# Loads of q issued from GpSimd's queue, those of k from SP's

## The diff under test

From chunk 2 on, the loads of q are issued by GpSimd's queue and no longer by SP's. They wait for the same two counters as before. GpSimd issues them all behind its three memsets and ahead of the rest of its program (the diagonal masks, then the low parts of the weights). Each load of q now has a semaphore of its own. SP's queue issues k and the pieces of w_in in the order that it had.

```diff
-        q_loaded = [sem(f"q_loaded{n}") for n in range(LOADS)]
+        q_loaded = [sem(f"q_loaded{n}") for n in range(CHUNKS)]
...
                 sp.dma_start(tiles_of(k_raw, c), k_v[:, t0:t0 + n, :])\
                     .then_inc(k_loaded[c % LOADS], 16)
-                if c >= BY_ACT:
-                    sp.dma_start(tiles_of(q_raw, c), q_v[:, t0:t0 + n, :])\
-                        .then_inc(q_loaded[c % LOADS], 16)
                 t0 += n
...
             pool.memset(diag[:, :, :], 0.0).then_inc(consts_ready, 1)
+            t0 = sum(chunk_tokens[0:BY_ACT])
+            for c, n in enumerate(chunk_tokens[BY_ACT:CHUNKS], BY_ACT):
+                if overwritten(c):
+                    pool.wait_ge(chunk_cut, overwritten(c))
+                    pool.wait_ge(squared, overwritten(c))
+                pool.dma_start(tiles_of(q_raw, c), q_v[:, t0:t0 + n, :])\
+                    .then_inc(q_loaded[c], 16)
+                t0 += n
             pool.wait_ge(consts_ready, 3)
...
-                act.wait_ge(q_loaded[c % LOADS], 16 * (c // LOADS) + 16)
+                act.wait_ge(q_loaded[c], 16)
```

## What the kernel has to compute

```python
qn = q / (norm(q, axis=tokens) + 1e-06)          # q, k, v: 1 x 6016 x 256
kn = k / (norm(k, axis=tokens) + 1e-06)
s = kn.T @ qn / tau                               # 256 x 256
a = exp(s - s.max(-1)); a /= a.sum(-1) + 1e-09
x = v @ a                                         # 6016 x 256
h = x @ w_in                                      # 256 -> 2048
x = (h * clip(h + 3, 0, 6) / 6) @ w_out           # 2048 -> 256
g = x @ w_gate                                    # 256 -> 1536
out = (silu(g) * (x @ w_val)) @ w2_out            # 1536 -> 256
```

## The kernel as it stood

| what | value |
|---|---|
| median of 3 runs | 1157.44 us (1157.13 to 1157.64) |
| profiled execution, its own time | 1157.46 us |
| its span in the trace | 1155.6 us |
| TensorE busy | 1151.8 us, 100% of the span |
| VectorE / ScalarE busy | 571.8 us / 497.6 us |
| GpSimd busy | 46.2 us |
| queue of SP (q1): packets, bytes | 57776, 32.91 MB |
| queue of ScalarE (q10): packets, bytes | 576, 0.66 MB |

### Profiler output for the unedited kernel

How to read it: one execution, slowest core, us unless ns; L and a number is a source line. 1 busy time by engine, 2 the same in 40 slices (tenths; PEclk the granted TensorE clock), 3 DMA queues, 4 the chain that set the end, 5 groups by cost and what they waited for, 6 DMA issues and landing times.

```text
span 1155.6 us, 14487 instructions
## 1 busy us (share of the span) xinstructions
PE 1151.8 (100%) x5298; PEld 968.9 (84%) x5298; DVE 571.8 (49%) x851; ACT 497.6 (43%) x824; POOL 46.2 (4%) x44
## 2 busy tenths in 40 slices
PE   9999999999999999999999999999999999999999
PEld 8888888888888888888888888888888888888998
DVE  8966345345435535535534544543553553553443
ACT  8876334334424424424433433442442442443342
POOL 0264100000000000000000000000000000000000
PEclk9999999999999999999999999999999999999999
DMA  9930000000001001001000000000100100000000
GB/s 366 331 95 1 1 19 19 1 18 18 0 0 36 0 0 36 0 0 36 0 0 18 18 0 18 18 0 0 36 0 0 32 0 0 19 1 1 19 1 14
DMA packets 58377, 33.90 MB, mean 29 GB/s; under 512 B 49008, under 2 KB 53232, under 8 KB 58352
## 3 DMA queue, kind: packets, MB, share of 16 engines
q1 hardware_dynamic: 57776, 32.91, 9.2%
q10 hardware_dynamic: 576, 0.66, 0.2%
HBM read 27.39 MB, written 6.16 MB: 29 GB/s over the span
## 4 chain that ended last, share of the span: by engine, by line
PE 100%; DVE 0%; DVEq 0%; issue 0%; POOL 0%; POOLq 0%
PE ps L995 55%; PE pair L1029 22%; PE y L1029 16%; PE ps L885 2%; PE ps L891 1%; PE ps L893 1%; PE y L1085 1%; PE pair L976 0%; PE y L976 0%; PE y L873 0%; PE pair L1085 0%; PE ps L1108 0%; PE pair L1066 0%; PE pair L1051 0%; DVE y_nat L824 0%; PE y L942 0%
## 5 line engine op out<-in xcount | busy, mean ns | idle before, releaser
L585 ACT ACTIVATE act_hi<-act_full 128x512 fp32r<-128x512 f32 (+1 forms) x336 | 209.5, 624 | 348.4 <-DVE act_full L807 204.2
L784 DVE TENSOR_TENSOR act_lo<-act_full,act_hi 128x512 fp32r<-128x512 f32 (+1 forms) x336 | 232.7, 693 | 232.5 <-ACT act_hi L585 232.5
L807 DVE TENSOR_TENSOR act_full<-factor,ps 128x512 f32<-128x512 f32 (+1 forms) x144 | 97.5, 677 | 227.5 <-PE ps L995 226.1
L795 DVE SCALAR_TENSOR_TENSOR act_full<-factor,ps 128x512 f32<-128x512 f32 (+1 forms) x192 | 129.4, 674 | 102.8 <-ACT factor L566 101.8
L566 ACT ACTIVATE factor<-ps 128x512 f32<-128x512 f32 (+1 forms) x192 | 113.2, 589 | 140.5 <-PE ps L995 140.4
L995 PE MATMUL ps<-vt_hi,eff_hi 128*128 128x512 f32 (+1 forms) x384 | 147.7, 385 | 0.0
L995 PE MATMUL ps<-vt_hi,eff_lo 128*128 128x512 f32 (+1 forms) x384 | 147.7, 385 | 0.0
L576 ACT ACTIVATE factor<-ps 128x512 f32<-128x512 f32 (+1 forms) x144 | 84.6, 588 | 142.8 <-PE ps L995 141.4
L995 PE MATMUL ps<-vt_lo,eff_hi 128*128 128x512 f32 (+1 forms) x384 | 145.7, 384 | 0.0
L1029 PE MATMUL pair<-act_hi,mid_hi 128*128 128x512 f32 (+1 forms) x378 | 145.6, 385 | 0.0
L1029 PE MATMUL pair<-act_hi,mid_lo 128*128 128x512 f32 (+1 forms) x378 | 145.6, 385 | 0.0
(11 more groups left out here) (152 smaller groups left out, 1343.9 us busy)
## 6 DMA issues: line engine op xcount, KB each, us to landing
out<-y_nat SPq DMA_DIRECT2D x45, 128.0 KB, 2.1
v_nat<-in_v SPq DMA_DIRECT2D x44, 128.0 KB, 2.5
k_raw<-in_k SPq DMA_DIRECT2D x9, 512.0 KB, 8.8
q_raw<-in_q SPq DMA_DIRECT2D x9, 512.0 KB, 9.7
win_raw<-in_moe_w_in SPq DMA_DIRECT2D x8, 256.0 KB, 10.0
mid_raw<-in_moe_w_out SPq DMA_DIRECT2D x4, 512.0 KB, 6.4
gate_raw<-in_moe_w_gate SPq DMA_DIRECT2D x2, 768.0 KB, 8.3
val_raw<-in_moe_w_val SPq DMA_DIRECT2D x2, 768.0 KB, 7.0
```

What stands on the lines that cost most here:

```text
L585: nc.scalar.activation(act_hi[:, slot, 0:w], act_full[t % 2][:, 0:w], ACT.Copy)\
L784: nc.vector.tensor_tensor(act_lo[:, slot, 0:w], act_full[t % 2][:, 0:w], act_hi[:, slot, 0:w].bitcast(F32), ALU.subtract)\
L795: nc.vector.scalar_tensor_tensor(act_full[t % 2][:, 0:w], factor[:, 0:w], 1.0, H[bank_of(b)][:, 0:w], ALU.min, ALU.mult)\
L807: nc.vector.tensor_tensor(act_full[t % 2][:, 0:w], factor[:, 0:w], H[bank_of(b + 1)][:, 0:w], ALU.mult)\
```

## A guess before measuring

The prediction took gapless TensorE to bound the first 46 us, and bandwidth to limit the loads. Queueing 2.4 us, less 0.75 given back and 0.3 of slack, made about +1.4 us: 1158.9 us, range 1157.2 to 1164.0.

## Measured

The edit hardly moved the run time (+0.23%).

| | before | after |
|---|---|---|
| median | 1157.32 us (1157.05 to 1158.28, 13 runs) | 1159.59 us (1158.99 to 1161.68, 13 runs) |
| ratio, 95% interval | | 1.0023 [1.0016, 1.003] |
| profiled execution: span | 1155.6 us | 1158.5 us |

The changed kernel is 2.27 us slower, and its runs spread over 2.7 us, where those of before spread over 1.2 us. The page of the changed kernel: TensorE is as busy as before (1152.2 us against 1151.8) in a span that is 2.9 us longer, and q now has a queue of its own, q0.

What follows compares the result with a forecast made beforehand.

Steps and rivals of the forecast that it cites:

- Nothing can be gained: First 46 us: TensorE works through 47 token tiles without a gap, so the change can gain nothing there.
- q gets ahead of k, and the path is ScalarE, then VectorE, then TensorE: Load queues: q in its own queue can be served ahead of k; lateness in ScalarE's and VectorE's chunk preparation reaches TensorE.
- The k of chunk 8 is the place: Chunk 8's k, already waited for 0.45 us: q of chunks 8 and 9, about 1 MB, go ahead, 2.4 us later.
- The slack that I read at the last chunk: Last chunk: VectorE finishes at 44.92 us, TensorE wants it at 45.24 us; 0.3 us is subtracted from the loss.
- Earlier issues give back 0.75 us: Slower DMA slices of 349 and 334 GB/s: earlier issues fill them, giving back about 0.31 MB, 0.75 us.
- a change within 0.2%: Whole kernel: time within 0.2% of before, chance 0.55, against 0.04 for faster and 0.41 for slower.
- GpSimd's work of issuing disturbs VectorE: VectorE's subtractions: 0.9 us in nine chunks, less 0.3 us slack in each, adds 5.4 us; 1164 us with the queueing.

## Review

### Why the prediction was right, and what in it was wrong

The main cause: with q in a queue of its own, the DMA engines take turns between q and k, so q of later chunks is moved ahead of a k that is wanted now. With q from chunk 6 on issued by GpSimd, q of chunks 8 and 9 landed at 21.1 and 23.2 us, ahead of the k of chunk 8 at 23.7 us; before, that k landed at 21.6 us and both of these q behind it. A late k makes ScalarE late, then VectorE, and TensorE, which had no gap in this stage, waits.

What this costs is read from when TensorE starts, and not from how long it waits: in the first two of the three profiled executions of the changed kernel its 20 opening matmuls took 3.9 us instead of 4.6, so that it came to the early chunks sooner and waited longer. It started the last four Gram matmuls at 48.10, 46.27 and 47.43 us, against 45.01 before. That is 3.1, 1.3 and 2.4 us later, in spans that are 2.9, 1.3 and 2.3 us longer.

The loss comes on two paths. With only the loads of q of chunks 2 to 5 on GpSimd's queue the kernel was 0.73 us above before (1158.24 against 1157.51; the interval of the ratio, 0.9997 to 1.0015, includes none), with only those from chunk 6 on 1.54 us (1159.05 against 1157.51, 1.0007 to 1.0025). That these add up to the 2.27 us of the whole change (1159.59 against 1157.32) shows little: each is known only to about 1 us, and the paths do not simply add, since the later of the two decides. In the second execution it was the k of chunk 8, though the early chunks had cost 0.9 us there too (by TensorE's timeline the 20 held matmuls began at 42.31 us, against 41.38 before). In the first and the third it was the early chunks: VectorE had finished the last chunk there 0.3 us before TensorE came to it.

**Nothing can be gained.** Right. In the profiled execution of before TensorE was busy without a gap in the stage, and SP's 13 saved issues bought nothing.

**q gets ahead of k, and the path is ScalarE, then VectorE, then TensorE.** Right. Between 7.0 and 9.2 us SP's queue moved 0.34 MB and GpSimd's 0.55 MB, where SP's alone had moved 0.90 MB. With q from chunk 6 on issued by GpSimd, the k of chunk 8 took 11.3 us to land; when each of these loads of q was made to wait for an earlier k, it took 8.4 us. The time was no better (1160.19 us), since q then made ScalarE wait up to 2.3 us. The Trainium skill's page "DMA: Bandwidth & Descriptors" (section "Queues, rings and completion order") says that each DMA engine goes round its queues packet by packet. The trace agrees: 159 and 170 packets in that stretch. The packets were 3.5 KB on average on the queue of q and 2.0 KB on SP's, so q got 1.6 times the bytes, which the prediction did not consider.

**The k of chunk 8 is the place.** Right in size, but not the only place. The step said that this k would come 2.4 us later. With the first loads of q back on SP, ScalarE started on it at 23.70 us instead of 21.65, 2.05 us later, and the last four Gram matmuls started 1.86 us later, which is the whole loss in that trace (1.9 us). ScalarE's wait grew only from 0.45 to 1.09 us, because ScalarE came to it late itself. In the second execution of the changed kernel ScalarE started on this k 1.45 us later, at 23.10 us, and the span was 1.3 us longer.

What the step overlooked were the early chunks, which decided the other two executions. Chunk 2 is one: its k landed at 5.9 us before and at 9.1, 6.4 and 8.1 us in the three executions of the changed kernel. In the first, TensorE started chunk 2 at 11.18 us instead of 9.64, and a slower clock then cost it another 1.5 us (last section). Chunk 5 is the other, and the tightest of the early ones: before, VectorE finished it at 13.78 + 1.22 = 15.00 us, and TensorE's first matmul on it began at 15.24 us (VectorE's timeline of the kernel before, then TensorE's, with the first matmul on chunk 2 ahead of it):

```profile
13.78 1.22 DVE L663 TENSOR_TENSOR parts<-q_raw,parts 128x1024 fp32r<-128x1024 f32 x1
```

```profile
9.64 0.40 PE L885 MATMUL ps<-parts 128*128 128x512 f32 x1
...
15.24 0.40 PE L885 MATMUL ps<-parts 128*128 128x512 f32 x1
```

The slack that I read at the last chunk is not the only one: the 0.24 us at chunk 5 was passed in the second and third executions, where TensorE started that chunk at 16.04 and 17.49 us, 0.8 and 2.25 us later. The slack at the last chunk was also smaller than the 0.3 us of the sum: TensorE started the matmuls on it at 45.01 us and not at 45.24, so it was 0.1 us.

**Earlier issues give back 0.75 us.** This term was mis-sized. Issues that SP no longer had to make were to fill two slow slices of the DMA rate in the first 7 us. In the first execution these went from 349 and 334 GB/s to 367 and 338, which is (18 + 4) GB/s x 2.25 us = 0.05 MB, or 0.12 us at 0.41 MB/us. In the second and third executions the DMA engines had moved 1.74 and 1.66 MB by 6.75 us, against 1.60 MB before: 0.14 and 0.06 MB, at most 0.35 us.

The forecast was +1.4 us, and +2.27 us was measured. Where the k of chunk 8 decided, the loss in the trace was 1.3 and 1.9 us, so that part was sized well. Where the early chunks decided, which the sum did not have, it was 2.9 and 2.3 us. Part of the closeness is luck: the gain that came out smaller and the delay of 2.4 us that came out at 2.05 and 1.45 us go against each other. I gave the greatest chance to a change within 0.2%, and the measured 0.23% lies just outside.

**GpSimd's work of issuing disturbs VectorE.** This was named as the way to 1164 us, and did not happen. GpSimd's issues took 0.53 us each, and VectorE's subtractions of 128x1024 had a median of 1.22 us, as before. Only GpSimd's diagonal masks, which now fall at 36 to 39 us, stretched two subtractions, to 1.30 us each.

A single trace nearly misled me. The profiled execution of the changed kernel showed one wait, at chunk 2, and no other, so it looked as if the opening were the whole cause. That execution (1160.31 us) was above the median, and its late chunk 2 made every later load early enough. Not settled is why the same k, that of chunk 2, lands at 6.4 us in one execution and at 9.1 us in another. The share of SP's queue does not tell: in all three executions it had moved as many bytes as the k of chunks 0 to 2 have, 0.66 MB, by 5.8 to 6.0 us, and what differs is when the last bytes of chunk 2 came. Nor is it settled whether SP's own later loads of k add to it: holding those back let this k land at 7.5 us, inside that spread.

### What to carry to other kernels

Where bandwidth is the limit, one queue in the order of use is worth more than the issues that a second queue saves: a queue of its own lets loads that are wanted later share the DMA engines with one that is wanted now. Before splitting loads over queues, list the slack of every chunk, and not only of the last one or of the one that waits already. Where loads compete, read more than one execution before naming the place of a loss. And measure a delay by when an engine starts, compared with before: an engine that is already late waits less than the load is late, and one that is early waits more.

### What the runs showed of the hardware that was not expected

After the wait of 2.31 us in the first profiled execution of the changed kernel, TensorE's granted clock fell. The windows table of TensorE, VectorE, ScalarE and GpSimd (busy us, number of instructions), with the granted clock, DMA share and GB/s at the end:

```profile
7.20:9.00 1.80, 1.67 (x12) 1.32 (x10) 0.07 (x1) 0.00 (x0) 0.00 (x0) 1.00 1.02 398
9.00:11.20 2.20, 0.02 (x1) 0.02 (x1) 1.37 (x3) 1.89 (x4) 0.00 (x0) 0.91 1.03 420
11.20:14.60 3.40, 3.40 (x13) 3.06 (x14) 3.36 (x6) 3.18 (x7) 0.53 (x1) 0.55 1.03 389
```

Between 11.2 and 14.6 us it was 0.55 on average, mostly the lower level (1.2 GHz), and the steps of TensorE in the chain took 0.43 us instead of 0.23. Four steps, from 11.18 to 14.53 us, took 3.35 us where they take 4 x 0.47 = 1.88 at the full clock: this fall cost 1.5 us on top of the 1.5 us by which chunk 2 started late. After the waits of 1.37 and 1.49 us in the two other executions the clock stayed at the higher level (1.00 from 16 to 20 us), and this cost was absent.

The second surprise is the size of the packets. Between 4.0 and 5.0 us all loads in service are of chunks with 2 KB or less in a row of a partition. In the kernel before SP's queue moved them in packets of 0.25 MB / 140 = 1.8 KB; in the changed kernel GpSimd's queue, with q of chunk 2, had packets of 0.20 MB / 53 = 3.8 KB. Here are SP's queue before and GpSimd's after (packets, MB, busy share):

```profile
q1 hardware_dynamic: 140, 0.25, 76.4%
```

```profile
q0 software_dynamic: 53, 0.20, 52.2%
```

So rows of the same length made larger packets on GpSimd's queue, and with turns taken by packets (159 and 170 between 7.0 and 9.2 us) that gave it the larger share of the bytes.
